# Dense network of a fused model: six groups of 512 tokens, both layers interleaved, result stored transposed

### What does this kernel compute?

```python
q, k, v, a_re, a_im: (4, 8, 768, 48)
x = attn(q, k, v, a_re, a_im).transpose(0, 2, 1, 3).reshape(3072, 384)
x = moe(x, w_skip, w_gate, w1, w2)      # x plus gate * expert(x) for the tokens that compute

def _moe2_ref(x, w_in, w_out):          # x (3072, 384), w_in (384, 2048), w_out (2048, 384)
    h = x @ w_in
    g = np.maximum(0.01 * h, h)
    return (g @ w_out).astype(np.float32)
```

### What does the change do?

The groups hold four tiles, 512 tokens, and there are six of them. The stage is one stream of 96 blocks: the matmuls of the first layer for block g are followed by those of the second layer for block g - 2 (`LAG`), across the borders of groups. The second layer now has `w_out` as the stationary operand and the hidden units as the moving one, so that its three accumulators hold 128 outputs x 512 tokens each, and the result is stored as (384, 3072); its transpose is taken behind the launch. The split hidden units are kept in a ring of four blocks (`HR`), `dense_xT` has two buffers, and the rows of the next group are turned and split behind blocks 4, 6 and 8 of a group. The loops over groups are written out. In the diff, removed lines of the large part are left out, as they stand above.

```diff
--- before.py
+++ after.py
@@ -1192,25 +1192,28 @@
-def dense(nc, x_dram, sorted_y_dram, out, mem, psum, sem):
...
+def dense(nc, x_dram, sorted_y_dram, out_t, mem, psum, sem):
+    DM, N = out_t.shape
+    KD, MD = DM // P, DM // P
+    T = TG * TILE
+    NG = N // T
     W_in, W_out = mem["w_in_split"], mem["w_out_split"]
     KF = W_out.shape[2]
     X, Y, row = (mem[n].rearrange("p (i n) -> p i n", i=TG) for n in ("dense_x", "dense_y", "row"))
-    xT = mem["dense_xT"].rearrange("p (c k t) -> p c k t", c=2, k=KD)
-    hT = mem["dense_hT"].rearrange("p (c k t) -> p c k t", c=2, k=KF)
+    xT = mem["dense_xT"].rearrange("p (g c k t) -> p g c k t", g=2, c=2, k=KD)
+    hT = mem["dense_hT"].rearrange("p (r c t) -> p r c t", r=HR, c=2)
     low = mem["low"].rearrange("p (a t) -> p a t", a=3)
     act_h = mem["leaky"].rearrange("p (a t) -> p a t", a=3)
-    ob = mem["out"].rearrange("p (a n) -> p a n", a=TG)
+    ob = mem["out"].rearrange("p (a t) -> p a t", a=MD)
     gate, slot_i, ident = mem["gate"], mem["slot_int"].bitcast(U32), mem["identity"]
-    psH, psO, psT = [b[:, 0:T] for b in psum[0:3]], [b[:, 0:DM] for b in psum[3:5]], [b[:, 0:T] for b in psum[5:8]]
-    assert KD == 3
-    ov = out.rearrange("(i p) n -> p i n", p=TILE)
+    psH, psO, psT = psum[0:3], psum[3:6], psum[6:8]
+    ov = out_t.rearrange("(m p) t -> m p t", p=P)
     xv = x_dram.rearrange("(i p) n -> p i n", p=TILE)
+    LAST = NG * KF
+
+    TURN = (5, 7, 9)
...
-    s_oc = sem("out_copied")
-    s_st = [sem(f"out_stored_{n}") for n in range(TG)]
+    s_oc = [sem(f"out_copied_{m}") for m in range(MD)]
+    s_used = sem("dense_hidden_used")
+    s_st = [sem(f"out_stored_{m}") for m in range(MD)]
...
@@ -1247,122 +1249,159 @@
 
         @block.sync
         def _(sp):
...
             def store(n):
...
+                for m in range(MD):
+                    sp.wait_ge(s_oc[m], n + 1)
+                    sp.dma_start(ov[m, :, n * T:(n + 1) * T], ob[:, m]).then_inc(s_st[m], 16)
+            for n in range(NG):
+                if n:
+                    sp.wait_ge(s_row, n * TG)
+                sp.dma_start(X, xv[:, n * TG:(n + 1) * TG]).then_inc(s_x, 16)
+                if n >= 2:
+                    store(n - 2)
+            store(NG - 2)
             store(NG - 1)
...
+            for m in range(MD):
+                sp.wait_ge(s_st[m], 16 * NG)
         @block.vector
         def _(dve):
             def rows(n):
...
                 dve.wait_ge(s_x, n * 16 + 16)
+                if n:
+                    dve.wait_ge(s_tr, n * KD)
                 for i in range(TG):
                     dve.wait_ge(s_gath[i], n * 16 + 16)
...
+                    nc.vector.scalar_tensor_tensor(row[:, i], Y[:, i], gate[:, n * TG + i:n * TG + i + 1],
                                                    X[:, i], ALU.mult, ALU.add).then_inc(s_row, 1)
...
+            def x_low(n, k):
+                dve.wait_ge(s_xh, n * KD + k + 1)
+                nc.vector.tensor_tensor(xT[:, n % 2, 1, k], psT[(n * KD + k) % 2], xT[:, n % 2, 0, k].bitcast(F32),
+                                        ALU.subtract).then_inc(s_xl, 1)
+            def out_block(n, m):
+                dve.wait_ge(s_o, n * MD + m + 1)
+                if n:
+                    dve.wait_ge(s_st[m], n * 16)
+                nc.vector.tensor_copy(ob[:, m], psO[m]).then_inc(s_oc[m], 1)
             rows(0)
...
+            for k in range(KD):
+                x_low(0, k)
+            rows(1)
+            for g in range(LAST + 1):
+                n, f = divmod(g, KF)
+                if g < LAST:
+                    dve.wait_ge(s_low, g + 1)
+                    if g >= 3:
+                        dve.wait_ge(s_hl, g - 2)
+                    nc.vector.tensor_tensor(act_h[:, g % 3], low[:, g % 3], psH[g % 3], ALU.max).then_inc(s_act, 1)
+                if g >= 1:
+                    dve.wait_ge(s_hh, g)
+                    nc.vector.tensor_tensor(hT[:, (g - 1) % HR, 1], act_h[:, (g - 1) % 3], hT[:, (g - 1) % HR, 0].bitcast(F32),
+                                            ALU.subtract).then_inc(s_hl, 1)
+                if f in TURN and n + 1 < NG:
+                    x_low(n + 1, TURN.index(f))
+                if f == KF - 4 and n + 2 < NG:
+                    rows(n + 2)
+                if f == 1 and n:
+                    out_block(n - 1, 1)
+            out_block(NG - 1, 1)
         @block.scalar
         def _(act):
...
+            def x_high(n, k):
+                act.wait_ge(s_tr, n * KD + k + 1)
+                if n >= 2:
+                    act.wait_ge(s_h, (n - 1) * KF)
+                nc.scalar.copy(xT[:, n % 2, 0, k], psT[(n * KD + k) % 2]).then_inc(s_xh, 1)
+            def out_block(n, m):
+                act.wait_ge(s_o, n * MD + m + 1)
+                if n:
+                    act.wait_ge(s_st[m], n * 16)
+                nc.scalar.copy(ob[:, m], psO[m]).then_inc(s_oc[m], 1)
+            for k in range(KD):
+                x_high(0, k)
+            for g in range(LAST + 1):
+                n, f = divmod(g, KF)
+                if g < LAST:
+                    act.wait_ge(s_h, g + 1)
+                    if g >= 3:
+                        act.wait_ge(s_act, g - 2)
+                    nc.scalar.mul(low[:, g % 3], psH[g % 3], 0.01).then_inc(s_low, 1)
+                if g >= 1:
+                    act.wait_ge(s_act, g)
+                    old_n, old_f = divmod(g - 1 - HR, KF)
+                    if old_n >= 0 and old_f == KF - 1:
+                        act.wait_ge(s_o, (old_n + 1) * MD)
+                    elif old_n >= 0:
+                        act.wait_ge(s_used, old_n * (KF - 1) + old_f + 1)
+                    nc.scalar.copy(hT[:, (g - 1) % HR, 0], act_h[:, (g - 1) % 3]).then_inc(s_hh, 1)
+                if f in TURN and n + 1 < NG:
+                    x_high(n + 1, TURN.index(f))
+                if f == 1 and n:
+                    out_block(n - 1, 0)
+                    out_block(n - 1, 2)
+            out_block(NG - 1, 0)
+            out_block(NG - 1, 2)
         @block.tensor
         def _(pe):
...
+            def turn(n, k):
                 pe.wait_ge(s_row, n * TG + TG)
+                if n * KD + k >= 2:
+                    pe.wait_ge(s_xl, n * KD + k - 1)
+                for i in range(TG):
+                    ins = nc.tensor.transpose(psT[(n * KD + k) % 2][:, i * P:(i + 1) * P], row[:, i, k * P:(k + 1) * P], ident)
+                ins.then_inc(s_tr, 1)
+            def first(g):
+                n, f = divmod(g, KF)
+                if f == 0:
+                    pe.wait_ge(s_xl, n * KD + KD)
+                if g >= 3:
+                    pe.wait_ge(s_act, g - 2)
                 for k in range(KD):
...
+                    for a, b in SPLIT:
+                        ins = nc.tensor.matmul(psH[g % 3], W_in[:, a, k, f * P:(f + 1) * P], xT[:, n % 2, b, k],
+                                               start=(k == 0 and (a, b) == SPLIT[0]), stop=(k == KD - 1 and (a, b) == SPLIT[-1]))
+                ins.then_inc(s_h, 1)
+            def second(g):
+                n, f = divmod(g, KF)
+                pe.wait_ge(s_hl, g + 1)
+                for m in range(MD):
+                    if f == 0 and n:
+                        pe.wait_ge(s_oc[m], n)
+                    for a, b in SPLIT:
+                        ins = nc.tensor.matmul(psO[m], W_out[:, a, f, m * P:(m + 1) * P], hT[:, g % HR, b],
+                                               start=(f == 0 and (a, b) == SPLIT[0]), stop=(f == KF - 1 and (a, b) == SPLIT[-1]))
+                    if f == KF - 1:
+                        ins.then_inc(s_o, 1)
+                    elif m == MD - 1:
+                        ins.then_inc(s_used, 1)
+            for k in range(KD):
+                turn(0, k)
+            for g in range(LAST + LAG):
+                if g < LAST:
+                    first(g)
+                if g >= LAG:
+                    second(g - LAG)
+                n, f = divmod(g, KF)
+                if f + 1 in TURN and n + 1 < NG:
+                    turn(n + 1, TURN.index(f + 1))
+LAG = 2
+HR = 4
 SPLIT = [(0, 0), (0, 1), (1, 0)]
-TG = 3
+TG = 4
 
...
-            mem |= memory(scope, dense_x=TG * DM, dense_y=TG * DM, row=TG * DM, low=3 * T, leaky=3 * T, out=TG * DM)
-            mem["dense_xT"] = scope.enter_context(nc.sbuf_tensor("dense_xT", [P, 2 * KD * T], F32R))[:, :]
-            mem["dense_hT"] = scope.enter_context(nc.sbuf_tensor("dense_hT", [P, 2 * KF2 * T], F32R))[:, :]
+            mem |= memory(scope, dense_x=TG * DM, dense_y=TG * DM, row=TG * DM, low=3 * T, leaky=3 * T, out=KD * T)
+            mem["dense_xT"] = scope.enter_context(nc.sbuf_tensor("dense_xT", [P, 2 * 2 * KD * T], F32R))[:, :]
+            mem["dense_hT"] = scope.enter_context(nc.sbuf_tensor("dense_hT", [P, HR * 2 * T], F32R))[:, :]
...
-    args.append(nc.dram_tensor("result", (B * S, inputs["moe2_w_out"].shape[1]), F32, kind="ExternalOutput").ap())
```

(41 more changed lines are left out.)

### What does the profiler show before the change?

The page is one execution under the profiler, slowest core; times in us unless marked ns, Lnnn a source line. Parts: engine busy times, 40 slices in busy tenths (PEclk is TensorE's granted clock), DMA queues, the critical chain, the costliest instruction groups (busy, mean ns, idle before and its releaser), DMA issues. The chain is left out here.

```text
span 1235.1 us, 18840 instructions
## 1 busy us (share of the span) xinstructions
PE 911.0 (74%) x6265; PEld 839.8 (68%) x6266; DVE 590.7 (48%) x1397; ACT 419.5 (34%) x803; POOL 75.2 (6%) x113
## 2 busy tenths in 40 slices
PE   0222499931222899783999899499999999999999
PEld 0221499931221799742777677499989899899998
DVE  6999835539999454315121222252332515143241
ACT  4566433234665432130111211142332414132241
POOL 1000000000000000000010101311010101000000
PEclk9956599975655799985999999799999999999999
DMA  4121212112120021191964451301010101100000
GB/s 110 63 77 59 85 31 59 40 41 75 41 97 19 7 53 40 40 328 41 346 217 140 146 207 44 100 20 51 13 51 13 45 26 31 38 25 32 13 7 20
DMA packets 46048, 89.27 MB, mean 72 GB/s; under 512 B 4417, under 2 KB 31297, under 8 KB 45601
## 3 DMA queue, kind: packets, MB, share of 16 engines
q1 hardware_dynamic: 36128, 67.66, 16.0%
q0 software_dynamic: 4224, 12.98, 4.2%
q10 hardware_dynamic: 5632, 7.87, 2.1%
HBM read 72.76 MB, written 15.73 MB: 72 GB/s over the span
## 5 line engine op out<-in xcount | busy, mean ns | idle before, releaser
L498 PE MATMUL bank<-attention 128*96 128x128 f32 x384 | 78.7, 393 | 236.0 <-ACT attention L260 147.2
L498 PEld LDWEIGHTS bank<-attention 128*96 128x96 f32 x384 | 68.8, 187 | 245.0 <-ACT attention L260 155.5
L1338 PE MATMUL bank<-dense_xT,w_in_split 128*128 128x384 f32 x1152 | 208.9, 342 | 19.6 <-DVE dense_xT L1281 18.5
L1338 PEld LDWEIGHTS bank<-dense_xT,w_in_split 128*128 128x128 f32 x1152 | 205.4, 193 | 23.2 <-DVE dense_xT L1281 21.1
L1353 PE MATMUL bank<-w_out_split,dense_hT 128*128 128x384 f32 x1152 | 201.7, 335 | 0.0
L1353 PEld LDWEIGHTS bank<-w_out_split,dense_hT 128*128 128x128 f32 x1152 | 199.5, 188 | 0.0
L1289 DVE TENSOR_TENSOR leaky<-low,bank 128x384 f32<-128x384 f32 x128 | 70.6, 554 | 61.6 <-ACT low L1313 61.3
L1313 ACT ACTIVATE low<-bank 128x384 f32<-128x384 f32 x128 | 63.0, 492 | 108.1 <-PE bank L1338 108.1
L1281 DVE TENSOR_TENSOR dense_xT<-bank,dense_xT 128x384 fp32r<-128x384 f32 x24 | 12.1, 552 | 174.2 <-ACT dense_xT L1307 174.0
L549 PE MATMUL bank<-attention 96*96 96x96 f32 x512 | 85.9, 249 | 0.2
L551 PE MATMUL bank<-attention 96*96 96x96 f32 x512 | 85.2, 248 | 0.0
(11 more groups left out here) (173 smaller groups left out, 1314.9 us busy)
## 6 DMA issues: line engine op xcount, KB each, us to landing
w_even<-in_moe_w SPq DMA_DIRECT2D x8, 1536.0 KB, 10.1
w_odd<-in_moe_w SPq DMA_DIRECT2D x8, 1536.0 KB, 9.3
attention<-in_a_re SPq DMA_DIRECT2D x16, 288.0 KB, 2.9
attention<-in_a_im SPq DMA_DIRECT2D x16, 288.0 KB, 3.2
attention<-in_v POOLq DMA_DIRECT2D x16, 288.0 KB, 4.9
attention<-in_k SPq DMA_DIRECT2D x16, 288.0 KB, 3.7
attention<-in_q SPq DMA_DIRECT2D x16, 288.0 KB, 4.1
x_rows<-attention ACTq DMA_DIRECT2D x16, 288.0 KB, 2.6
```

Source lines behind the costliest of these rows:

```text
L498: ins = nc.tensor.transpose(psT[n % 4][:D2, i * P:(i + 1) * P], tile[:, (j % NB) * TPB + i].rearrange("p c d -> p (c d)"), ident)
L1338: ins = nc.tensor.matmul(psH[f % 3], W_in[:, a, k, f * P:(f + 1) * P], xT[:, b, k], start=(k == 0 and (a, b) == SPLIT[0]), stop=(k == KD - ...
```

### What were the times without the change?

| what | value |
|---|---|
| time, median of 3 runs | 1238.13 us (1237.03 to 1238.51) |
| time of the profiled execution | 1236.71 us |
| its span | 1235.1 us |
| TensorE busy | 911.0 us, 74% of the span |
| VectorE busy, ScalarE busy | 590.7 us (48%), 419.5 us (34%) |
| first layer of the dense stage, L1338 | 1152 matmuls, 208.9 us busy |
| second layer, L1353 | 1152 matmuls, 201.7 us busy |
| turning the rows, L1328 | 72 transposes, 10.2 us busy |
| granted clock of TensorE, 798 to 1236 us | 0.96 to 1.00 of full speed in six stretches |

### What was predicted before the run?

TensorE was taken to set the time of the dense stage: 1238.1 us less 8 for fewer instructions, less 17 for gaps, plus 3 added, gave about 1216 us, range 1209 to 1224 us, with 0.93 for faster.

### Faster or slower?

Change in run time: -2.4%.

| | before | after |
|---|---|---|
| time, median of 4 runs each | 1237.58 us | 1208.31 us |
| profiled execution, span | 1235.1 us | 1206.6 us |
| first dense product to last output copy | 434.1 us | 401.6 us |
| end of the span after the start of that copy | 2.8 us | 3.2 us |

The ratio is 0.9764 (0.9747 to 0.9781): 29 us faster. The profiled spans differ by 28.5 us, and that is the dense stage: 32.4 us less in the stream, 3.5 us more ahead of it and 0.4 us more behind it.

What follows compares the result with a forecast made beforehand.

Steps and rivals of the forecast that it cites:

- the price of the gaps: TensorE's waits between groups of the dense stage, for the split of the turned rows: about 17 us, all to go.
- the fixed cost of an instruction: Dense-stage products: about 14 ns go with each instruction, not the columns, so 576 fewer products save 8 us.
- the chain inside a block: Evaluation to subtract on VectorE and ScalarE: 2.8 us at 512 columns, within three half-blocks of 2.05 us, no new limit.
- what is added: Dense stage's ends: fourth gather, longer memset, third turn waiting for a bank, about 2.5 us; wider last copy and store, 0.4 us.
- The feared reverse: Whole dense stage: unbroken stream pulls granted clock to about 0.9, adding some 40 us, 1255 us; chance of slower 0.04.

### Why was the prediction wrong in size and right in direction?

The forecast was 1216 us with a range from 1209 to 1224; measured were 1208.31 us against 1237.58 us before. TensorE was named as the limit of the dense stage, and both mechanisms, fewer instructions and no gaps between groups, are there.

**Main cause of the gain: the gaps between groups are closed, and a gap cost half as much again as its own length.** With the kernel before changed only so that the next group's rows are split ahead of the output copies and `x_rows` is loaded one group earlier, the time was 1212.36 us against 1238.79 us, a ratio of 0.9796 (0.9768 to 0.9823), and the dense stage fell from 434.1 to 408.4 us. Neither wider products nor interleaved layers are in that kernel.

**The step that failed: the price of the gaps, put at 17 us.** The forecast took a gap to cost how long TensorE stands idle in it, and nothing behind it. Closing the gaps was worth 25.7 us of the stage:

| part | us |
|---|---|
| TensorE idle for the split of the rows, seven times 2.47 us | 17.3 |
| half clock, 3.4 us long, behind three gaps: first layers of 26.65, 26.67 and 26.58 instead of 25.25 us | 4.2 |
| starting again after a gap: 25.25 instead of 24.96 us for a first layer, seven times | 2.0 |
| second stop behind three other gaps, where TensorE waits for an evaluation that the late load of `x_rows` held up | 1.1 |
| starting again after this stop, 0.3 us three times | 0.9 |
| sum (the measured difference is 25.7) | 25.5 |

The start at full clock without a second stop, 25.25 us, was seen once in this kernel (the last group); the 0.3 us after a second stop follow from first layers of 25.97, 25.90 and 25.90 us. Part of this cost is lost overlap: a product lasts 0.33 us and the next one starts 0.17 us after it, so by this estimate each stop loses about 0.16 us more than the idle time shown. Where the rest of the 0.3 us comes from is open.

That the half clock comes from idle TensorE was shown from both sides. Twelve extra products in each gap of the kernel before left TensorE idle for 0.39 us there, and the stage was at full clock from 806 us on, with the same transfers running. That kernel took 1235.31 us, 3.1 us (1.6 to 4.7) less: at full clock TensorE ran into the second stop in these groups as well, so the three first layers became only 2.2 us shorter together. The changed kernel with the rows split only at the borders had the gaps again, and three stretches at half clock with a DMA share of 0.00; it took 1227.19 us, and its span is 18.9 us longer than the changed kernel's at only 12.3 us of added waits. The Trainium skill, on the page "TensorE: Matmul & The Clock Gate", section "Why this matters for your kernels", says that idle gaps between bursts of matmuls return the clock to half rate; the traces agree in kind, and gaps of 2.47 us were enough here in three of seven cases. Why these three is open: the gaps look alike in the profile.

The miss could be seen beforehand. Eight first layers of 25.25 us, eight second ones of 24.98 us, seven turns of 0.98 us and 17.3 us of gaps are 426.0 us, but the stage took 434.1 us. Of the 8.1 us left over, 1.9 are the half clock at the start of the stage (a first layer of 27.11 us), which the changed kernel has too, and 6.2 follow the gaps. With the 2.0 us for starting again, which the 25.25 us already hold, that makes the 8.2 us by which the gaps were priced too low. The forecast carried them into the new kernel as if they belonged to the products.

**Right: the fixed cost of an instruction.** Forecast were 8 us for 576 products fewer at 14 ns. With the changed kernel at 384 columns nine products took 1.56 us, at 512 columns 2.04 us: 173.3 and 226.7 ns, a slope of 2.4 GHz and about 13 ns that do not depend on the width. The stage differed by 7.4 us. The same page of the Trainium skill, section "Back-to-back issue gap", gives columns / 2.4 GHz plus 2.5 ns for isolated products at full clock; the slope agrees; the products here stand in a stream, and the constant measured, 13 ns, is some 11 ns larger.

**Right: the chain inside a block is no limit.** Over the 397 us from 806 to 1203 us TensorE was busy 397.00 us. An evaluation at 512 columns took 0.69 us on VectorE and 0.60 us on ScalarE (0.73 and 0.65 were estimated).

**Slightly short: what is added.** About 3 us were forecast for the fuller first group and the wider last store; the first product started 3.5 us later, 3.1 us of it behind the third gather, and the end after the last copy grew by 0.4 us.

**The feared reverse did not come.** An unbroken stream was the strongest way to a slower kernel, by a lower granted clock. The clock was 1.00 from 806 us to the end of the stream; it is the broken stream that lost it.

So the parts of the gain are by the stage's length: about 26 us for closed gaps, about 7.5 us for width, less 4 us at the ends. Interleaving the layers shows no further effect on the stream: 409.0 us with it and 408.4 us without, both at 384 columns and without gaps. It lets a ring of four blocks take the place of all split hidden units, but what that memory is worth was not tried.

### What carries over to other kernels?

Price an idle gap of TensorE with what follows it, the granted clock of the next microseconds, the slower start and late evaluations, ask whether one of these hides another (here the half clock hid a second stop, and removing it alone gave 0.7 us a time), and add up all pieces of a stage: what is left over belongs to something, and here most of it belonged to the gaps. Before fusing two layers, look at what each engine has standing ahead of the work that the next group waits for: putting one split ahead of the output copies and one load earlier gave most of this gain. Wider products pay only their share of a fixed cost, here 13 ns for each instruction saved, and a larger first group gives half of it back.

### What did the runs show of the hardware?

Gaps of about 2.5 us in a dense stream of products were followed by half clock in three of seven cases (kernel before, 2.47 us) and three of five (split at the borders, 1.05 and 1.40 us idle with four transposes between), for 3.4 us each time; gaps of 0.39 us (kernel before with extra products) were not, in seven cases. A first layer of 144 products takes 24.96 us in an unbroken stream and 25.25 us when it begins after a gap of 2.47 us; after only 0.39 us of idle time it took 25.23 us. So this part of the price was nearly the same at these two lengths of the stop. Removing a half-clock stretch can be paid for elsewhere: with the gaps filled the waits for evaluations rose from 1.1 to 2.3 us, and of 5 us expected 3.1 us (1.6 to 4.7) were measured.
